# Attention, then two mixtures of experts: the order of the first attention steps, and transposes without a reader

### What does this kernel compute?

```python
# q, k, v: 2 x 8 heads x 768 x 64; n_sink = 4, window = 128
scores = scale * np.matmul(q, k.transpose(0, 1, 3, 2))
keep = is_sink | in_window
scores = np.where(keep, scores, -1000000000.0)
scores = scores - np.max(scores, axis=-1, keepdims=True)
a = np.exp(scores)
a = a / (np.sum(a, axis=-1, keepdims=True) + 1e-09)
x = np.matmul(a, v)                      # then laid out as 1536 x 512
...
for e in range(4):                       # first mixture, F = 1024
    h = np.maximum(x @ w1[e], 0.0)
    out += p[:, e:e + 1] * (h @ w2[e])
...
for e in range(8):                       # second mixture
    mask = expert_idx == e
    h = np.maximum(x[mask] @ w1[e], 0.0)
    out[mask] = gate_w[mask, None] * (h @ w2[e])
```

### What was edited?

In the split of the first weight pieces, ScalarE's cast stays where it was, and VectorE's subtraction is a step of its own, `split_w_lo`, which for the first load comes one tick after the cast, in the first part of the next attention step. For the later loads it stands right behind the cast, as before. Masks 1 and 2 and the split of the first value tile are put ahead of step 0; mask 3 stays in step 2. The load of the first weight piece is issued after the third load of queries and keys and no longer before the loop, the second one after the fourth. Each of the steps 0 to 5 has eight more transposes of the identity at its end, into a bank that nobody reads.

```diff
--- before.py
+++ after.py
@@ -164,6 +164,9 @@
         yield ("split_qk", 0, 0, True, True)
         yield ("score", 0, 0)
         yield ("split_qk", 0, 1, True, True)
+        yield ("mask", 1)
+        yield ("mask", 2)
+        yield ("split_v", 0)
         for t in range(UNITS + 3):
             done = max(t - 3, 0) // PAIRS
             if 1 <= t <= UNITS:
@@ -181,14 +184,16 @@
             yield ("tick", done)
             if t + 2 < UNITS:
                 yield ("split_qk", *divmod(t + 2, PAIRS), True, True)
-            if t < UNITS and t % PAIRS == 1:
+            if PAIRS < t < UNITS and t % PAIRS == 1:
                 yield ("split_v", t // PAIRS)
             if t < UNITS and t % (NB * PAIRS) == PAIRS + 1:
                 yield ("split_sinks", t // (NB * PAIRS))
-            if t in (0, 1, 2):
-                yield ("mask", t + 1)
+            if t == 2:
+                yield ("mask", 3)
             if t + 1 < UNITS:
                 yield ("score", *divmod(t + 1, PAIRS))
+            if t < PAIRS + 2:
+                yield ("warm", t)
             yield ("tick", done)
 
     def dense_attention():
@@ -228,6 +233,7 @@
             yield ("up", u, f, 1)
             if u in loads and f % 2 == 0:
                 yield ("split_w", load_of[u], W1P + f // 2)
+                yield ("split_w_lo", load_of[u], W1P + f // 2)
             yield ("tick",)
         for t in tiles_of_use(u):
             for part in range(FT):
@@ -239,6 +245,7 @@
                 at = (t - t0) * FT + part
                 if new_next and at % 4 == 1 and at // 4 < W1P:
                     yield ("split_w", load_of[u + 1], at // 4)
+                    yield ("split_w_lo", load_of[u + 1], at // 4)
                 yield ("tick",)
         if u + 1 == len(uses):
             yield ("norms", 0, G - 1)
@@ -263,10 +270,14 @@
 
     for k in range(ticks_until(needs(0) if near else G)):
         go_on_attending()
-        if near and k % 3 == 2 and 2 <= k // 3 < 2 + W1P:
-            plan.append(("split_w", 0, k // 3 - 2))
+        t = k // 3
+        if near and k % 3 == 0 and 3 <= t < 3 + W1P:
+            plan.append(("split_w_lo", 0, t - 3))
+        if near and k % 3 == 2 and 2 <= t < 2 + W1P:
+            plan.append(("split_w", 0, t - 2))
     for k in range(0 if near else W1P):
         plan.append(("split_w", 0, k))
+        plan.append(("split_w_lo", 0, k))
     u = 0
     while u < len(uses):
         together = [v for v in range(u, len(uses)) if needs(v) == needs(u)]
@@ -570,14 +581,12 @@
             for n in range(RAWS):
                 load_qk(eng, once, n)
             load_v(eng, once, 0)
-            if near:
-                load_w(eng, once, 0)
             for step in plan:
                 kind = step[0]
                 if kind == "split_qk" and raw_no[step[1:]] + RAWS < len(raws):
                     load_qk(eng, once, raw_no[step[1:]] + RAWS)
-                    if near and raw_no[step[1:]] == 0:
-                        load_w(eng, once, 1)
+                    if near and raw_no[step[1:]] < RING_A - 1:
+                        load_w(eng, once, raw_no[step[1:]])
                 elif kind == "split_v" and step[1] + 1 < G:
                     load_v(eng, once, step[1] + 1)
                     if near and step[1] == 0:
@@ -1082,7 +1091,7 @@
                         once.wait_ge(x_hi, 2 * (2 * g + half) + h + 1)
                         eng.tensor_tensor(x_place(xTl, g, half, h), head_out(h), x_place(xTh, g, half, h).bitcast(F32),
                                           ALU.subtract).then_inc(x_lo, 1)
-                elif kind == "split_w":
+                elif kind == "split_w_lo":
                     _, l, k = step
                     n, u = l * WP + k, loads[l]
                     hi, lo = split_of(k)
@@ -1353,6 +1362,10 @@
                             eng.matmul(o, q_hl[:, head, :], k_h[:, head, lo:hi], start=True, stop=False)
                             last = eng.matmul(o, q_hl[:, head, :], k_l[:, head, lo:hi], start=False, stop=True)
                         last.then_inc(scored, 1)
+                elif kind == "warm":
+                    once.wait_ge(ident_made, 1)
+                    for k in range(8):
+                        eng.transpose(moe_bank[2][:, 0:P], ident[:, :], ident[:, :])
                 elif kind == "turn":
                     _, g, p, r = step
                     n = g * PAIRS + p
```

### What did one profiled run look like?

How to read it: one execution, slowest core, us unless ns; L and a number is a source line. 1 busy time by engine, 2 the same in 40 slices (tenths; PEclk the granted TensorE clock), 3 DMA queues, 4 the chain that set the end, 5 groups by cost and what they waited for, 6 DMA issues and landing times. The chain is left out here.

```text
span 911.1 us, 12770 instructions
## 1 busy us (share of the span) xinstructions
PE 847.4 (93%) x4560; PEld 751.8 (83%) x4560; DVE 463.4 (51%) x885; ACT 413.9 (45%) x793; POOL 213.0 (23%) x260
## 2 busy tenths in 40 slices
PE   3699899999999999999999999999992899899995
PEld 2589799898989989898998989989972787687884
DVE  2675565652356465245646514345416656647452
ACT  4675564642446455244544423234322446546350
POOL 7764323411142231123322000000002021021210
PEclk9799999999999999999999999999995899999998
DMA  4541343431144262114424211335105729648250
GB/s 149 193 141 58 129 153 117 158 127 50 58 137 162 83 197 81 59 49 149 157 76 139 86 42 53 100 126 163 46 35 176 241 96 343 210 156 304 69 191 24
DMA packets 48475, 115.72 MB, mean 127 GB/s; under 512 B 4919, under 2 KB 4935, under 8 KB 48400
## 3 DMA queue, kind: packets, MB, share of 16 engines
q1 hardware_dynamic: 44096, 104.25, 34.2%
q0 software_dynamic: 2576, 7.39, 2.4%
q10 hardware_dynamic: 1728, 3.15, 0.9%
HBM read 108.47 MB, written 7.08 MB: 127 GB/s over the span
## 5 line engine op out<-in xcount | busy, mean ns | idle before, releaser
L1295 PE MATMUL bank<-xTh,w1h 128*128 128x384 f32 (+2 forms) x544 | 181.9, 334 | 1.7 <-DVE xTl L1083 1.7
L1297 PE MATMUL bank<-xTh,w1l 128*128 128x384 f32 (+2 forms) x544 | 180.3, 332 | 0.0
L1296 PE MATMUL bank<-xTl,w1h 128*128 128x384 f32 (+2 forms) x544 | 180.3, 331 | 0.0
L1295 PE MATMUL bank<-w2h,hTh 128*128 128x512 f32 x384 | 155.2, 404 | 0.0
L1296 PE MATMUL bank<-w2l,hTh 128*128 128x512 f32 x384 | 151.6, 395 | 0.0
L1297 PE MATMUL bank<-w2h,hTl 128*128 128x512 f32 x384 | 151.5, 395 | 0.0
L896 ACT ACTIVATE hTh<-bank 128x384 fp32r<-128x384 f32 (+2 forms) x136 | 64.4, 473 | 191.3 <-PE bank L1297 191.3
L1097 DVE SCALAR_TENSOR_TENSOR hTl<-bank,hTh 128x384 fp32r<-128x384 f32 (+2 forms) x136 | 72.3, 531 | 120.8 <-ACT hTh L896 120.1
L1295 PEld LDWEIGHTS bank<-xTh,w1h 128*128 128x128 f32 x544 | 104.1, 191 | 3.0 <-DVE xTl L1083 2.4
L1296 PEld LDWEIGHTS bank<-xTl,w1h 128*128 128x128 f32 x544 | 104.0, 191 | 0.6
L1297 PEld LDWEIGHTS bank<-xTh,w1l 128*128 128x128 f32 x544 | 103.9, 191 | 0.0
(11 more groups left out here) (181 smaller groups left out, 1456.8 us busy)
## 6 DMA issues: line engine op xcount, KB each, us to landing
ring_a<-w1a SPq DMA_DIRECT2D x52, 512.0 KB, 3.5
ring_a<-w2a SPq DMA_DIRECT2D x52, 512.0 KB, 4.2
ring_b<-w1b SPq DMA_DIRECT2D x32, 512.0 KB, 5.7
ring_b<-w2b SPq DMA_DIRECT2D x32, 512.0 KB, 8.6
raw_qk<-qk SPq DMA_DIRECT2D x48, 256.0 KB, 3.0
raw_v<-v SPq DMA_DIRECT2D x12, 256.0 KB, 2.7
x<-acc ACTq DMA_DIRECT2D x12, 256.0 KB, 2.0
raw_vs<-vsinks SPq DMA_DIRECT2D x2, 192.0 KB, 2.6
```

The source lines that it names most:

```text
L1295: eng.matmul(o, ah, bh, start=start, stop=False)
L1296: eng.matmul(o, ah, bl, start=False, stop=False)
L1297: return eng.matmul(o, al, bh, start=False, stop=stop)
```

### How fast was the old version?

| | before |
|---|---|
| median of 3 runs | 914.12 us (913.16 to 916.46) |
| profiled execution, its own time | 912.86 us |
| its span in the profile | 911.1 us |
| TensorE matmul busy | 847.4 us (93%) |
| VectorE busy | 463.4 us (51%) |
| ScalarE busy | 413.9 us (45%) |
| GpSimd busy | 213.0 us (23%) |
| TensorE matmul busy in the first 80 us | 54.49 us |
| granted clock, mean over the span | 0.971 |

### Did it help?

Change in run time: -0.37%.

| | before | after |
|---|---|---|
| median of 7 runs | 913.16 us (911.36 to 916.46) | 910.59 us (908.39 to 910.77) |
| profiled execution, its own time | 912.86 us | 908.39 us |
| its span in the profile | 911.1 us | 906.7 us |
| TensorE matmul busy | 847.4 us (93%) | 847.9 us (94%) |
| TensorE matmul busy, 10 to 20 us | 2.88 us | 7.16 us |

The ratio is 0.9963, with a 95% interval of 0.9946 to 0.9981: 2.6 us less by the medians. The profiled execution gained more, 4.4 us of span.

The account below looks back on a forecast made before the run. TensorE was taken to wait for GpSimd until the first attention tile is done, and to be nearly full after about 40 us. 3.5 - 0.5 + 2.8 = 5.8 us off 914.1 gave 908.3 us, between 903.5 and 913.5.

Parts of the forecast that it names:

- 3.5 us for the new order of the steps: First attention tile: masks and values moved up (1.5 us) plus weight subtractions moved away (2.0 us) save 3.5 us.
- 0.5 us lost by the 48 extra transposes: First attention steps: transposes cost TensorE about 2.2 us a step at half clock, mostly inside its waits; 0.5 us lost.
- 2.8 us gained by the earlier full clock: From 40 us on: the transposes may bring TensorE's full clock sooner, up to 3 us back, 2.8 us taken.
- Masks and values up front: Before the third unit's keys: they fill GpSimd's idle 2.90 us but delay those keys a little; 1.5 us saved.
- the subtractions out of the way: First attention tile: VectorE's 1.66 us weight subtraction no longer delays minimum and reciprocal, for which GpSimd idled 2.71 us; 2.0 us saved.
- six microseconds from 40 us on: After 40 us: six microseconds of full TensorE at half clock, which an earlier full clock would turn into up to 3 us.
- The lead of the steps: First attention steps: the 3.5 us saved should reach the end, as TensorE is nearly always full after about 40 us.
- The strongest rival: First attention steps: clock stays at half, transposes delay the real ones and eat the 3.5 us; about 915 us; slower 0.04.

### Why was the prediction right, and for which wrong reasons?

**The outcome.** 908.3 us was forecast, in a range of 903.5 to 913.5; 910.59 was measured, so the range held. The gain was forecast at 5.8 us and measured at 2.6, by a ratio of 0.9963: under the 0.5% that got a chance of 0.6. The forecast was a sum of 3.5 us for the new order of the steps, 0.5 us lost by the 48 extra transposes and 2.8 us gained by the earlier full clock that they should bring. The range says little for it: the 913.16 us of the kernel before lie inside it too.

**The main cause is the new order, not the transposes.** The new order is the masks and first values ahead of the first step, the weight subtractions a step after their casts and the first weight loads later. With the new order alone the kernel took 908.82 us against 913.88 beside it (ratio 0.9945, interval 0.9919 to 0.9972). With the 48 transposes alone it took 913.77 us (1.0006, 0.9978 to 1.0033). With both it took 910.59 and, measured again, 910.12 us (0.9963 and 0.9962). The later weight loads were not measured alone, but the third unit's queries and keys were cast at 10.71 us before and at 10.64 us with masks, values and loads moved, so they bring nothing that shows there.

**Masks and values up front, and the subtractions out of the way: 3.5 us.** The sum counted 1.5 us for the first and 2.0 us for the second. Alone, masks and values up front gave 3.9 us (909.70 against 913.55), the later subtractions 3.8 us (909.73), both together 5.1 us (908.82 against 913.88). On the steps themselves, by the subtraction of keys that GpSimd makes for each unit of attention (the ninth, near 40 us before), the lead over the kernel before was 2.9, 1.6 and 2.3 us: the first term was counted too low, the second a little too high, and both together gave less than the 3.5 us. What the sum missed is the second part of the effect. TensorE runs at half clock, 1.2 GHz, until it rises to 2.4, and from about 40 us on it is nearly always busy, so it pays for most of every microsecond at half clock. In the traces the full clock came at 46.0 us (with 3.4 us of half clock again from 59.7 us) and at 58.7 us in the kernel before, and between 39.5 and 41.4 us with either part of the new order or both. From the ninth keys to the eighteenth, at 87.38 us before, the new order's lead grew from 2.3 to 5.6 us against the first of these traces (87.38 - 81.79) and from 2.4 to 8.8 us against the second (90.57 - 81.79). The medians differ by 5.1 us, so the first is nearer to a usual pair.

**The transposes cost 0.5 us and bring 2.8 us by the clock: the step that failed.** The forecast had them bring the full clock sooner, and priced six microseconds from 40 us on. They do bring it sooner, at 19 us in place of 39.5 with the same order. But between 10 and 20 us GpSimd sets the pace (before, it was busy for 7.24 of these 10 us and TensorE for 2.88), so little can be gained there. The clock was then lost again, in one execution near 32.5 us and in the other at 35.0 us, while TensorE sat idle for 5.3 and 6.2 us before the mixture, and it rose for good at 42.8 and 41.8 us, later than without them. The Trainium skill says in "TensorE: Matmul & The Clock Gate", section "HAM oscillation — how this bites in real kernels", that a long idle stretch of TensorE puts it back to half clock. The traces agree, as both falls lie in the idle stretch, but it is not the only way: in the second execution the clock also fell at 24.7 us, where the longest idle stretch since 18 us had been 1.4 us. With 32 more transposes in the gap the fall came at 36.9 us and the rise at 40.3 us. That kernel took 908.33 us, no better than the new order with no transposes.

So the measured time holds 0 us where 2.8 us less 0.5 were counted: a net gain of 2.3 us would be a ratio of 0.9975, just outside the interval of the transposes alone. The comparison of 0.9963 with 0.9945 leaves open whether they even cost something; the intervals overlap. One trace is on the forecast's side for most of its length: with the transposes alone the full clock came at 43.0 us, and the kernel was 3.1 us ahead of the profiled kernel before from 84 us to 634 us. It lost that around the start of the second mixture, 1.2 us being left at 742 us and 0.1 at the end. The forecast let what the first steps save reach the end; whether it is usually lost there is not known, but the median kept none of it.

**The lead of the steps is lost before the mixture begins.** The forecast let the lead of the steps reach the end, and named overlap with the subtractions only in passing. In the changed kernel the lead was 3.8 us at the scaling of the fifth unit, and 0.1 us at the first matmul of the mixture (36.59 against 36.72). The fourth weight subtraction had been put in front of the attention output's subtraction, and it took 1.97 us and not 1.27, beside GpSimd's work. Moved behind it, the mixture began at 34.91 us as foreseen. The time did not follow (911.06 us, ratio 0.9968). The profiled execution of that kernel stayed at half clock until 62.7 us, but it took 915.15 us, well over the median, so why the usual execution gained nothing stays open. This wait is real, and closing it alone gained nothing that was measured.

**The strongest rival,** transposes that eat the gain, to about 915 us, was priced with a clock that stays at half. What the runs show is milder: alone the transposes change nothing.

**What stays open.** There is one trace of most kernels and two of two. That the new order brings the full clock sooner as a rule is what its traces and its medians agree on; how often each kernel's executions have it at which time isn't shown, and the mean clock cannot tell it. Nor is it shown what decides when the clock rises: the kernel whose mixture began first, at 34.91 us, had its full clock last, at 62.7 us. That the terms of the new order do not add up (3.9 and 3.8 us alone, 5.1 together) is measured and not explained.

### What carries over to other kernels?

Work that is put in to warm the matmul engine pays only if the full clock lasts until the matmul engine sets the pace; here it rose 20 us too early and fell in an idle stretch just before the stage that needed it. Taking work out of the way of the waits that lead up to that stage did more, and the same kernel ran with its clock rising 13 us apart in two executions, so one trace of each side is not enough when the difference is under 1%. Read the clock from the duration of like matmuls first, and from the clock column only behind its first change.

### What did the runs show of the hardware that was not expected?

- **TensorE stayed at half clock while it was full.** In the second trace of the kernel before it was busy without a break from 39.95 to 58.7 us, and in the one with the last subtraction later from 38 to 62.7 us, matmuls back to back, before the clock rose. The Trainium skill tells in "TensorE: Matmul & The Clock Gate", section "What you observe", of a clock that doubles early in such work; these two traces do not agree with that, and the measurement decides.
- **The clock column starts at 1.00 whatever the clock is.** All the traces show 1.00 from the first microsecond, and in all of them the first scores, of 128 columns, followed each other every 0.21 us near 7 us, as matmuls of 128 columns did later under 0.50; at full clock it was 0.11 us. An execution that is at half clock until 58.7 us has a mean of 0.982, one that is at full clock by 31.4 us and loses it from 32.4 to 46.0 us has 0.971.
- **GpSimd and VectorE hold each other up.** GpSimd's scaling of 128x512 took 1.04 us alone, and 1.82 to 2.05 us when VectorE's 128x1024 subtraction had begun just before it; that subtraction took 1.22 us alone, and 1.97 to 2.08 us when a GpSimd operation was under way or began with it. The Trainium skill has this in "SBUF — State Buffer", section "SBUF: two separate sides", as a port pair that one of the two locks for its whole instruction. The numbers agree: the scaling that began at 34.74 us ended 0.9 us after the subtraction that ended at 35.75 us, near the 1.04 us that it takes alone.
